# Value products with the values stationary, x turned after its copy, and the first tile's order changed

**Profile.** How to read it: one execution, slowest core, us unless ns; L and a number is a source line. 1 busy time by engine, 2 the same in 40 slices (tenths; PEclk the granted TensorE clock), 3 DMA queues, 4 the chain that set the end, 5 groups by cost and what they waited for, 6 DMA issues and landing times.

```text
span 580.9 us, 9124 instructions
## 1 busy us (share of the span) xinstructions
PE 550.1 (95%) x2950; PEld 449.7 (77%) x2951; DVE 404.3 (70%) x891; ACT 287.4 (49%) x570; POOL 66.8 (11%) x141
## 2 busy tenths in 40 slices
PE   4699999999999998999999999999899999999994
PEld 3488878885788887788887777778688888888883
DVE  6747665768722329933257999999887787887782
ACT  5566767676222227732246566545544444544441
POOL 5101100003334300001210000000300000300002
PEclk9889999999999999999999999999999999999998
DMA  9945412390280005310122323200100000100001
GB/s 195 195 94 123 96 56 73 111 344 20 78 284 19 18 18 188 138 19 18 36 73 73 101 81 108 74 0 1 73 2 1 0 0 1 72 0 0 0 0 73
DMA packets 57630, 41.47 MB, mean 71 GB/s; under 512 B 33408, under 2 KB 47744, under 8 KB 57600
## 3 DMA queue, kind: packets, MB, share of 16 engines
q1 hardware_dynamic: 52912, 34.23, 21.0%
q0 software_dynamic: 2464, 6.83, 3.5%
q10 hardware_dynamic: 2224, 0.04, 0.2%
HBM read 38.32 MB, written 6.30 MB: 77 GB/s over the span
## 4 chain that ended last, share of the span: by engine, by line
PE 69%; DVE 13%; ACT 6%; issue 5%; DMA 3%; SPq 2%; POOL 0%; DVEq 0%; POOLq 0%; ACTq 0%
PE bank L1008 15%; PE bank L994 14%; PE bank L960 10%; PE bank L940 9%; PE bank L643 6%; PE bank L718 3%; DVE w_split_all L1696 3%; PE bank L693 2%; ACT act_l L1230 2%; DVE act_r L1683 2%; DVE g_split L1709 2%; DVE act_e L1677 2%; PE bank L723 2%; ACT act_l L1232 2%; PE bank L737 2%
## 5 line engine op out<-in xcount | busy, mean ns | idle before, releaser
L1008 PE MATMUL bank<-w_split_all,g_split 128*128 128x512 f32 x564 | 137.3, 393 | 2.1 <-ACT w_raw L1247 1.6
L994 PE MATMUL bank<-yT,w_split_all 128*128 (+1 forms) x576 | 138.6, 390 | 0.8 <-DVE w_split_all L1696 0.8
L1008 PEld LDWEIGHTS bank<-w_split_all,g_split 128*128 128x128 f32 x564 | 104.8, 188 | 28.7 <-ACT g_split L1240 5.1
L994 PEld LDWEIGHTS bank<-yT,w_split_all 128*128 128x128 f32 x576 | 108.0, 188 | 23.6 <-issue 1.2
L1230 ACT ACTIVATE act_l<-act_e,twos 128x512 f32<-128x512 f32 x48 | 34.8, 725 | 74.4 <-DVE act_e L1677 74.4
L960 PE MATMUL bank<-e_split,hT_slot 128*128 128x512 f32 x288 | 68.5, 394 | 0.0
L1631 DVE TENSOR_SCALAR h_slot<-bank 128x512 f32<-128x512 f32 x24 | 16.4, 690 | 74.6 <-PE bank L940 74.4
L940 PE MATMUL bank<-e_split,xT_slot 128*128 128x512 f32 x288 | 67.4, 390 | 0.0
L940 PEld LDWEIGHTS bank<-e_split,xT_slot 128*128 128x128 f32 x288 | 54.0, 188 | 11.1
L960 PEld LDWEIGHTS bank<-e_split,hT_slot 128*128 128x128 f32 x288 | 53.2, 188 | 10.5
L1224 ACT ACTIVATE act_e<-bank 128x512 f32<-128x512 f32 x48 | 28.6, 596 | 46.7 <-PE bank L994 46.7
(11 more groups left out here) (250 smaller groups left out, 750.0 us busy)
## 6 DMA issues: line engine op xcount, KB each, us to landing
e_raw<-in_moe_w_dram SPq DMA_DIRECT2D x32, 512.0 KB
w_raw<-in_moe_w_in_dram SPq DMA_DIRECT2D x16, 256.0 KB, 2.7
w_raw<-in_moe_w_out_dram SPq DMA_DIRECT2D x16, 256.0 KB, 3.0
k_raw<-in_k_dram SPq DMA_DIRECT2D x6, 512.0 KB, 6.6
q_raw<-in_q_dram SPq DMA_DIRECT2D x12, 256.0 KB, 3.2
v_tile<-in_v_dram SPq DMA_DIRECT2D x12, 256.0 KB, 4.8
x_store<-x_tile SPq DMA_DIRECT2D x12, 256.0 KB, 2.8
v_side<-v_tile SPq DMA_DIRECT2D x8, 80.0 KB, 3.2
```

The costliest lines, as they stand in the source:

```text
L994: last = pe.matmul(bank[:, HIDDEN_BANKS[f % 4], :], w_split(f)[:, wp, 0, c * P:(c + 1) * P], yT[:, yp, c, bass.ds(b * TB, TB)], start=(c = ...
L1008: last = pe.matmul(bank[:, OUT0 + t, :], g_split[:, f % 2, gp, t * P:(t + 1) * P], w_split(f)[:, wp, 1, :], start=(f == 0 and gp == 0 and ...
```

**Old kernel.**

| | us |
|---|---|
| median of 3 runs | 583.01 (582.13 to 583.86) |
| profiled execution, time / span | 582.68 / 580.9 |
| TensorE busy, whole span | 550.1 |
| VectorE / ScalarE busy, whole span | 404.3 / 287.4 |
| one full tile of attention (84 to 91.75): TensorE / VectorE / ScalarE busy | 7.75 / 4.52 / 5.58 |
| granted TensorE clock, 20 to 24 / 24 to 34 / 84 to 91.75 | 0.93 / 0.52 / 1.00 of full speed |
| TensorE busy, 20 to 24 / 24 to 34 | 1.15 / 9.81 |
| x divided by the sums on VectorE (`finish_x`), each | 0.691 |
| logits kept on VectorE, each | 0.166 |
| one unpaired float32 instruction that streams 512 columns (chain of waits at 129.62: 0.86 for 2) | 0.43 |

**Reference program.**

```
v_sum = v.reshape(B, H, nb, 32, D).mean(axis=3); k_sum = k.reshape(B, H, nb, 32, D).max(axis=3)
scores_all = concat([where(|i - j| < 16, q @ k.T / 8, -1e9), q @ k_sum.T / 8 + log(32)])
a = exp(scores_all - max); a = a / (sum(a) + 1e-09)
x = a @ concat([v, v_sum])                       # B=2, H=8, S=768, D=64 -> 1536 x 512
logits = x @ w_gate + modality_bias[modality_id]; e = argmax(logits); gate = softmax(logits)[e]
x = gate * (relu(x @ w1[e]) @ w2[e])             # 8 experts, 512 -> 1024 -> 512
h = x @ w_in; out = (h * tanh(softplus(h))) @ w_out   # 512 -> 2048 -> 512
```

**Change tried.** The main value products take the values as stationary operand (64 columns for each head, the two heads of a pair in the two column halves) and stream the turned probabilities; the side products swap their operands as well. So x comes out turned and not divided. ScalarE copies it (`keep_xT`), TensorE turns it back to rows (`transpose_x`), and VectorE divides it there (`finish_x`). The gate's logits are taken per head from the undivided x, with the gate's weights spread over head pairs (`wg_pair`, 16 columns), and VectorE divides and adds them up. The order on the engines moves with that. The row store of a step is issued before its value loads, the loads come in two steps and not three, and the side copies of the second batch a step later. The first tile's scores stand after four of the six value-mean groups, and the wait for the side copies stands just ahead of their use. At the end the last logits are issued before the last x is turned back.

```diff
@@ -348,12 +351,13 @@
                 load_queries(g)
-                if g < 6:
-                    load_values(T + 2 * (g - 3))
-                    load_values(T + 2 * (g - 3) + 1)
-                if g == 5:
+                if g > 3:
+                    store_x(g - 4)
+                if g < 5:
+                    for i in range(KB):
+                        load_values(T + KB * (g - 3) + i)
+                if g == 6:
                     load_sides(1)
-                store_x(g - 3)
@@ -380,6 +384,7 @@
+            store_x(G - 4)
@@ -489,6 +494,7 @@
             g.iota(tab_i[:, :, :], pattern=[[0, E], [1, NTAB]], base=0, channel_multiplier=0).then_inc(s["tokens_numbered"], 1)
+            g.memset(wg_pair[:, :, :, :], 0.0).then_inc(s["wg_spread"], 1)
...
@@ -669,7 +675,8 @@
                                          start=(t == 0), stop=(t == T - 1), tile_position=(0, r0))
-                last.then_inc(s["vsum_psum"], 1)
+                if t == T - 1:
+                    last.then_inc(s["vsum_psum"], 1)
@@ -711,35 +718,42 @@
-                    pe.wait_ge(s["x_made"], i)
-                for hh in range(HG):
-                    head = kk * HG + hh
-
-                    pe.matmul(bank[:, OB, head * D:(head + 1) * D], pT_main[:, hh, :],
-                              v_tile[i // T][:, i % T, head * D:(head + 1) * D], start=(hh == 0), stop=False, skip_group_check=True)
+                    pe.wait_ge(s["xT_copied"], i)
+                for c in range(HG // 2):
+                    pair = kk * HG // 2 + c
+                    for odd in range(2):
+                        rows = slice(odd * D, (odd + 1) * D)
+                        pe.matmul(bank[rows, OB, pair * P:(pair + 1) * P],
+                                  v_tile[i // T][:, i % T, pair * P + odd * D:pair * P + (odd + 1) * D], pT_main[:, 2 * c + odd, :],
+                                  start=(c == 0), stop=False, skip_group_check=True, tile_position=(0, odd * D))
                 pe.wait_ge(s["pT_side_copied"], 2 * i + kk + 1)
-                for hh in range(HG // 2):
-                    c = kk * HG // 2 + hh
-                    last = pe.matmul(bank[:, OB, c * P:(c + 1) * P], pT_side[:, hh, :], v_side[i // T][:, i % T, c, :],
+                for c in range(HG // 2):
+                    pair = kk * HG // 2 + c
+                    last = pe.matmul(bank[:, OB, pair * P:(pair + 1) * P], v_side[i // T][:, i % T, pair, :], pT_side[:, c, :],
                                      start=False, stop=True, skip_group_check=True)
                 last.then_inc(s["pv_psum"], 1)
-            def transpose_x(i, qn):
+            def transpose_x(i, qn, at=TBK):
                 pe.wait_ge(s["qT_copied"], qn)
-                pe.wait_ge(s["x_made"], i + 1)
-                transposes(bank[:, TBK, :], x_tile[:, :], DC, s["xT_psum"])
-
-            def logit(i):
-
                 pe.wait_ge(s["xT_copied"], i + 1)
                 for c in range(DC):
-                    last = pe.matmul(bank[:, LB, LCOL:LCOL + E], xT_tile[:, c, :], wg[:, c, :], start=(c == 0), stop=(c == DC - 1))
+                    last = pe.transpose(bank[:, at, c * P:(c + 1) * P], xT_tile[:, c, :], ident[:, :])
+                last.then_inc(s["x_psum"], 1)
+
+            def logit(i):
+
+                if i == 0:
+                    pe.wait_ge(s["wg_spread"], 3)
+                pe.wait_ge(s["xT_copied"], i + 1)
+                for c in range(DC):
+                    last = pe.matmul(bank[:, LB, LCOL + 2 * E * c:LCOL + 2 * E * (c + 1)], xT_tile[:, c, :],
+                                     wg_pair[:, c, :, :].rearrange("p two e -> p (two e)"), start=True, stop=True)
                 last.then_inc(s["logits_psum"], 1)
             transpose_q(0)
             pe.wait_ge(s["means_made"], 4)
-            value_means(0, OB)
+            value_means(0, OB, range(0, 4))
@@ -747,11 +761,10 @@
             score(0, 1)
+            value_means(0, OB, range(4, T))
             pe.wait_ge(s["qT_copied"], 1)
             transpose_q(1)
-            pe.wait_ge(s["small_loaded"], 32)
             pe.wait_ge(s["probs_padded"], 1)
-            pe.wait_ge(s["vside_loaded0"], 64)
@@ -796,6 +809,7 @@
                     pe.wait_ge(s["vsum_copied_dve"], 1)
+                    pe.wait_ge(s["vside_loaded0"], 64)
@@ -806,7 +820,7 @@
                 if m is not None:
-                    pe.wait_ge(s["xT_copied"], i)
+                    pe.wait_ge(s["x_made"], i)
@@ -830,6 +844,7 @@
                 if more == 0:
+                    pe.wait_ge(s["x_made"], G - 1)
@@ -881,10 +896,10 @@
             first_hidden(0, 0)
-            transpose_x(G - 1, G)
-            first_hidden(0, 1)
             pe.wait_ge(s["logits_made"], G - 1)
             logit(G - 1)
+            first_hidden(0, 1)
+            transpose_x(G - 1, G, PS)
@@ -1082,8 +1097,8 @@
             def keep_xT(i):
-                act.wait_ge(s["xT_psum"], i + 1)
-                a.copy(xT_tile[:, :, :], bank[:, 7, :].rearrange("p (c n) -> p c n", n=P)).then_inc(s["xT_copied"], 1)
+                act.wait_ge(s["pv_psum"], 2 * i + 2)
+                a.copy(xT_tile[:, :, :], bank[:, 6, :].rearrange("p (c n) -> p c n", n=P)).then_inc(s["xT_copied"], 1)
@@ -1094,16 +1109,15 @@
             spread_sums(0)
+            exponents(0, 0)
             keep_even_means(0, 6)
             keep_q(1)
-            exponents(0, 0)
-            exponents(0, 1)
             def tile_step(i, is_first=False, more=2, m=None):
+                if not is_first:
+                    keep_xT(i - 1)
                 keep_main(i, 0)
-                if not is_first:
-                    exponents(i, 1)
-                    keep_xT(i - 1)
+                exponents(i, 1)
@@ -1153,8 +1167,8 @@
             first_slot()
+            keep_xT(G - 1)
             split_piece(0, 2)
-            keep_xT(G - 1)
@@ -1318,26 +1332,31 @@
                 dve.wait_ge(s["inv_made"], 4 * i + 2 * kk + 1)
-                d.reciprocal(p_inv[:, kk * HG:(kk + 1) * HG], p_eps[:, kk * HG:(kk + 1) * HG]).then_inc(s["inv_made"], 1)
+                d.reciprocal(p_inv[:, i % 2, kk * HG:(kk + 1) * HG], p_eps[:, kk * HG:(kk + 1) * HG]).then_inc(s["inv_made"], 1)
                 dve.wait_ge(s["pT_side_psum"], 2 * i + kk + 1)
                 d.tensor_copy(pT_side[:, :, :], bank[:, 5, 0:2 * P].rearrange("p (c n) -> p c n", n=P)).then_inc(s["pT_side_copied"], 1)
-            def finish_x(i):
-                dve.wait_ge(s["pv_psum"], 2 * i + 2)
+            def finish_x(i, at=7):
+                dve.wait_ge(s["x_psum"], i + 1)
                 dve.wait_ge(s["inv_made"], 4 * i + 4)
                 if i > 0:
                     dve.wait_ge(s["x_stored"], 16 * i)
-                    dve.wait_ge(s["xT_psum"], i)
-                d.tensor_tensor(heads(x_tile[:, :]), heads(bank[:, 6, :]),
-                                p_inv[:, :].unsqueeze(2).broadcast_to([P, H, D]), ALU.mult).then_inc(s["x_made"], 1)
+                d.tensor_tensor(heads(x_tile[:, :]), heads(bank[:, at, :]),
+                                p_inv[:, i % 2, :].unsqueeze(2).broadcast_to([P, H, D]), ALU.mult).then_inc(s["x_made"], 1)
             def keep_logits(i, scored):
                 dve.wait_ge(s["logits_psum"], i + 1)
+                dve.wait_ge(s["inv_made"], 4 * i + 4)
                 dve.wait_ge(s["scores_psum"], scored)
-                d.tensor_tensor(logits[:, i, :], bank[:, LOGIT_AT[0], LOGIT_AT[1]:LOGIT_AT[1] + E], bias[:, 0, i, :], ALU.add).then_inc(s["logits_made"], 1)
+                d.tensor_tensor(head_logits[:, :, :], bank[:, LOGIT_AT[0], LOGIT_AT[1]:LOGIT_AT[1] + H * E].rearrange("p (h e) -> p h e", e=E),
+                                p_inv[:, i % 2, :].unsqueeze(2).broadcast_to([P, H, E]), ALU.mult).then_inc(s["parts_summed"], 1)
+                dve.wait_ge(s["parts_summed"], 2 * i + 1)
+                d.tensor_reduce(tile_logits[:, :], head_logits[:, :, :].rearrange("p h e -> p e h"), AX.X, ALU.add).then_inc(s["parts_summed"], 1)
+                dve.wait_ge(s["parts_summed"], 2 * i + 2)
+                d.tensor_tensor(logits[:, i, :], tile_logits[:, :], bias[:, 0, i, :], ALU.add).then_inc(s["logits_made"], 1)
@@ -1367,6 +1386,11 @@
             done(d.tensor_tensor(bias[:, 0], bias[:, 0], bias[:, 1], ALU.add))
+
+            dve.wait_ge(s["masks_made"], 9)
+            masked(0, 0, FIRST)
+            masked(0, 1, FIRST)
+            keep_odd_means(0, 6)
@@ -1376,10 +1400,9 @@
-            dve.wait_ge(s["masks_made"], 9)
-            masked(0, 0, FIRST)
-            keep_odd_means(0, 6)
-            masked(0, 1, FIRST)
+            dve.wait_ge(s["wg_spread"], 1)
+            for odd in range(2):
+                d.tensor_copy(wg_pair[odd * D:(odd + 1) * D, :, odd, :], wg[odd * D:(odd + 1) * D, :, :]).then_inc(s["wg_spread"], 1)
@@ -1440,6 +1463,8 @@
                     keep_first_rows()
+                if not is_first:
+                    finish_x(i - 1)
@@ -1453,8 +1478,6 @@
```

(16 more changed lines are left out.)

**Effect.** The edit saved 1.1% of the run time.

The kernel after took 576.2 us (median of 4 runs, 574.52 to 576.6), the one before 582.57 us (4 runs, 581.77 to 583.86). The ratio is 0.9887, with a 95% interval of 0.9867 to 0.9906: 6.4 us less. The profiled execution after took 576.3 us with a span of 574.5 us.

What follows compares the result with a forecast made beforehand. TensorE alone was taken to bound the full attention tiles, 7.75 us each. Gains of 4.5 us (products), 1 us (tiles with keys) and 2.5 us (start) summed to 8.0 us, giving 575.0 us, range 569.0 to 580.5.

Steps and rivals of the forecast that it cites:

- the turned value products: Full attention tiles: eight 64-column products in 0.56 us instead of 0.94 to 1.03; 0.5 us kept over nine tiles, 4.5 us.
- only 0.5 us of 0.85 arrives: Full attention tiles: TensorE work falls 0.85 us a tile, of which 0.5 us is kept as gain.
- TensorE waiting 0.35 us for ScalarE's exponentials: Full attention tiles: the second half's exponentials end later and TensorE arrives sooner, so it waits about 0.35 us.
- The start: First tile: turning probabilities and scoring the next tile go ahead of the wait for side copies, 2.5 us gained.
- up to 4 us of clock: Start: if the idle stretch shrinks, half clock behind it may give back up to 4 us, counted only in the range.
- The tiles with keys: Three tiles bound by VectorE's chain: x leaves (0.69 us), two logits operations come in; 0.3 us each, 1 us together.
- The last tile: Last attention tile: logits come sooner, but VectorE does more; no gain counted.
- The strongest way to a slower kernel: Longer ScalarE and VectorE orders set the pace, 0.4 us more a tile, start no better: about 588 us.

**Why the prediction was right.**

Predicted were 575.0 us and a range of 569.0 to 580.5; the kernel took 576.2 us. The direction and the size held, but several terms missed and made up for each other: that the total came within 1.2 us is in part luck.

- **Main cause: the turned value products.** The prediction put 4.5 us on them: 64-column weights in alternating column halves of TensorE, eight instructions in 0.56 us instead of 0.94 to 1.03, and 0.5 us a tile in nine tiles. They took 0.59 us, and a full tile fell from 7.75 to 7.24 us. With the first tile's old order put back, the kernel took 578.05 us, 4.5 us less than before. Its dense layers started 5.3 us earlier: 2.1 us came in the first tile (about 1.4 of it clock, by my estimate) and about 3 us behind it. So the sum's size held and its places did not. This kernel had the new order of the row stores and value loads as well, and the gain needs it (see the transfers below).
- **Mechanism.** A product alone in one half costs 109 ns: eight extra ones in the lower half added 0.87 us. Two halves run at once, so eight instructions with both halves cost 0.59 us and not 0.87. It isn't a matter of neighbours: with the four instructions of one half issued ahead of the other's, eight still took 0.59 us. The Trainium skill says, in TensorEngine Tiling (Array Packing), under Key Properties, that different tiles can execute weight loads and matmuls in parallel. The traces agree: instructions of the two halves start 7 to 13 ns apart.
- **The step that failed: why only 0.5 us of 0.85 arrives.** The prediction gave the rest to TensorE waiting 0.35 us for ScalarE's exponentials. In the full tiles there is no such wait: they end at 81.19 us and TensorE turns them at 81.33 us, busy for all 10 of the 10 us from 84 to 94. The main products gave 0.79 us, and the rest is in the side products, 0.64 us a half tile instead of 0.50, 0.28 us a tile. Their first instruction starts 0.20 us after the last main product (84.672 to 84.875), where it was 0.11 us (90.605 to 90.717), and their weight load shows 0.17 us of idle time. The Trainium skill says, under the same Key Properties, that a change of tiling mode drains the engine; the full-width side products now stand behind half-width ones, and the rows fit it, but no run isolated it. ScalarE does hold TensorE up in one place, behind the value means of the second batch: 0.5 us more for the copy of the turned probabilities, now behind that of the turned x, and 0.2 us for exponentials, so the stretch from 61.72 to 78.35 us took as long as before.
- **The start.** The prediction took 2.5 us for work moved under the wait for the side copies, the transfer of neighbour and summary rows (turning the probabilities and scoring the next tile, 1.09 and 1.53 us), and left up to 4 us of clock to the range. Those two rows were at half clock: at full clock the same work took 0.66 and 0.82 us, so the 2.5 us already held a part of the clock that was to be counted in the range alone. And the scores did not go fully under the wait, as TensorE idled 1.0 us for ScalarE's exponentials and 1.2 us for its copy of the queries, 2.2 us in place of 3.0. The first tile's order alone took the kernel to 579.6 us, 3.0 us less, 2.8 us of it by the end of the first tile. With the products the gain there was 4.84 us, of which I estimate 2.8 us to be clock: half clock lasted 10.2 us before, 6.8 us with either part and 3.4 us with both, in one execution each. Filling the old gap with 26 transposes that compute nothing left no half clock at the start and made the old kernel 2.0 us faster (580.55 us), so the idle stretch was its cause. The Trainium skill, in TensorE: Matmul & The Clock Gate, Part 1, calls the throttled clock the default that activity releases; this case shows 0.50 behind the idle stretch, 1.2 of 2.4 GHz, and 1.00 again at 33.7 us before and 27.5 us after, with TensorE at work.
- **The tiles with keys: missed.** 1 us was forecast, because dividing x (0.69 us) leaves VectorE's chain and only two logits operations come in. They took 9.8 us each before and after, and gained 0.4 us together, most of it ahead of the first one's side products. The division went to another place in the same loop, between the turned-back x and the next keys in the same bank, and three logits operations (0.73 us from first start to last end) stood ahead of the key copies.
- **The last tile.** Nothing was forecast, and 0.2 us was measured: from the end of its value products to the gather of the rows it is 14.13 us before (129.62 to 143.75 us) and 13.93 us after (121.67 to 135.60 us).
- **What the prediction did not see: the transfers.** It priced the new order of the row store at nothing. With the old order put back, the kernel took 583.32 us, 7.1 us more than the kernel after and the same as before it. VectorE waits there for stores that stand behind value loads and side copies: 7.1 us in two waits in the slowest execution, which took 587.22 us; that this equals the difference of the medians is chance, as that execution is 11 us over the kernel after. Half clock followed the second wait, and the shares of the two in the median run aren't shown. What this order is worth without the rest wasn't tried. Without it the whole of the rest brings nothing, though the first tile's order alone brought 3.0 us on the old transfers. The strongest way to a slower kernel was sought in ScalarE and VectorE, and lay in the transfer queue.
- **And a loss late.** Up to the dense layers the traces differ by 8.06 us, in the times by 6.4. The difference is 1.6 us of half clock after the first dense block: 24 instructions took 7.55 us and not 5.96. Both kernels idle 1.6 us there, so why it fell only after the change is open. It does not fall in every execution: the kernel with the first tile's old order kept 1.00 there, and the fastest run of the kernel after had the highest mean clock, 0.994 against 0.989 to 0.990, and took 574.52 us. With one half's products behind the other's, two executions at a mean clock of 0.990 took 576.46 and 576.62 us, and two at 0.996 and 0.997 took 573.92 and 573.61 us.

**What to carry to other kernels.**

When a head is 64 wide, make the 64-wide operand stationary and give both column halves work; count on 109 ns for each product of the half that has more of them (128 float32 columns here), and price the full-width instructions that follow. When x, a store of x and the next x share one buffer, moving a step later on the engines changes which store must have landed: look at what stands ahead of that store in its queue. Read the granted clock behind an idle stretch first: here 3 us of idle time cost 4.4 us more at half clock.

**What the runs showed of the hardware that I had not expected.**

- Two column halves run together even when the program issues four instructions of one half and then four of the other: starts 13 ns apart in pairs, pairs 109 ns apart (160 ns behind the first). With eight extra instructions in one half ahead, a product of the other half starts before the last of them, out of the program's order.
- 26 transposes that compute nothing made the kernel 2.0 us faster, with the clock at 1.00 where it was 0.50.
- The half clock stretches at the start measured 10.2, 6.8, 6.8, 3.4 and 0 us in one execution each of five kernels that differ only in a few microseconds of work and order. The same two idle stretches (1.0 and 1.2 us) were followed by 3.4 us of half clock in the kernel after and by none in the one with extra products.
- A row store of 256 KB landed after 5.98 us behind two value loads, and after 3.4 us in the median of the kernel after.
